# Attention inputs laid out a second time by token rows, tiles loaded in runs of 1,536 bytes

### What does this kernel compute?

```python
# q, k, v, a_re, a_im: (4, 8, 768, 48) float32
mag = np.sqrt(a_re * a_re + a_im * a_im)
scale = np.minimum(mag, 0.999) / (mag + 1e-06)
a_re_n, a_im_n = (a_re * scale, a_im * scale)
for t in range(S):
    new_re = ar * S_re - ai * S_im
    new_im = ar * S_im + ai * S_re
    kv = np.einsum('bhd,bhe->bhde', k[:, :, t], v[:, :, t])
    S_re, S_im = (new_re + kv, new_im)
    y[:, :, t] = np.einsum('bhd,bhde->bhe', q[:, :, t], S_re)
x = y.transpose(0, 2, 1, 3).reshape(3072, 384)
# experts: e = argmax(x @ w_gate + bias[modality]), x = prob[e] * relu(x @ w1[e]) @ w2[e]
# last:    out = (silu(x @ w_gate) * (x @ w_val)) @ w_out
```

### What does the change do?

The host makes a second copy of q, k, v, a_re and a_im, of shape (4, 768, 384), in which the eight heads of a token lie next to one another. The five places of the kernel that load attention tiles read these copies. A tile's line of 384 numbers is then one run of 1,536 bytes in memory, where it was eight runs of 192 bytes. Order, number and size of the loads, their semaphores and the tiles in the core are the same. The arrays in their own layout are passed as before, for the branch.

```diff
-def build(nc, q, k, v, a_re, a_im, modality_id, moe_w_gate, modality_bias, w1, w2,
+def build(nc, q, k, v, a_re, a_im, q_rows, k_rows, v_rows, a_re_rows, a_im_rows, modality_id, moe_w_gate, modality_bias, w1, w2,
           w_gate, w_val, w_out, out):
...
-            hsd = "h s d -> s h d"
-
             def load_a(m, half, parts=(0, 1)):
...
                     for j in parts:
-                        sp.dma_start(aas[m % 2][:, j, b].rearrange("p (h d) -> p h d", h=H),
-                                     (a_re, a_im)[j][b, :, m * P:(m + 1) * P, :].rearrange(hsd)).then_inc(c_aa[m % 2][half], 16)
+                        sp.dma_start(aas[m % 2][:, j, b], (a_re_rows, a_im_rows)[j][b, m * P:(m + 1) * P, :]
+                                     ).then_inc(c_aa[m % 2][half], 16)
...
-                for j, src in enumerate((q, k)):
-                    sp.dma_start(qk[:, m % 2, j, b].rearrange("p (h d) -> p h d", h=H),
-                                 src[b, :, m * P:(m + 1) * P, :].rearrange(hsd)).then_inc(c_in[b], 16)
+                for j, src in enumerate((q_rows, k_rows)):
+                    sp.dma_start(qk[:, m % 2, j, b], src[b, m * P:(m + 1) * P, :]).then_inc(c_in[b], 16)
...
                 for b in range(B):
-                    sp.dma_start(vv[:, m % 2, b].rearrange("p (h d) -> p h d", h=H),
-                                 v[b, :, m * P:(m + 1) * P, :].rearrange(hsd)).then_inc(c_v[m % 2], 16)
+                    sp.dma_start(vv[:, m % 2, b], v_rows[b, m * P:(m + 1) * P, :]).then_inc(c_v[m % 2], 16)
...
             for b in range(B // 2):
-                act_e.dma_start(aa[:, 1, b].rearrange("p (h d) -> p h d", h=H),
-                                a_im[b, :, 0:P, :].rearrange("h s d -> s h d")).then_inc(c_aa[0][0], 16)
+                act_e.dma_start(aa[:, 1, b], a_im_rows[b, 0:P, :]).then_inc(c_aa[0][0], 16)
...
+    for name in ("q", "k", "v", "a_re", "a_im"):
+        x = np.asarray(ins[name])
+        ins[name + "_rows"] = x.transpose(0, 2, 1, 3).reshape(x.shape[0], x.shape[2], -1)
```

### What does the profiler show before the change?

The page is one execution under the profiler, slowest core; times in us unless marked ns, Lnnn a source line. Parts: engine busy times, 40 slices in busy tenths (PEclk is TensorE's granted clock), DMA queues, the critical chain, the costliest instruction groups (busy, mean ns, idle before and its releaser), DMA issues.

```text
span 985.3 us, 15493 instructions
## 1 busy us (share of the span) xinstructions
PE 922.8 (94%) x5986; PEld 881.2 (89%) x5986; DVE 560.0 (57%) x960; ACT 376.5 (38%) x538; POOL 183.1 (19%) x207
## 2 busy tenths in 40 slices
PE   2599999999959999999999999999999999999996
PEld 0477878888849999999999999999999999999995
DVE  5989787746555666666653544445454544445442
ACT  7998997846343445444441010100101110011101
POOL 6335253532853111100000010100101010010101
PEclk9999999999959999999999999999999999999999
DMA  9996864230368977766511010100001010000000
GB/s 176 130 190 97 133 114 65 40 59 1 130 202 282 328 245 239 240 189 186 180 51 52 1 49 1 44 6 25 25 1 49 1 49 1 25 25 1 25 1 24
DMA packets 201782, 90.57 MB, mean 92 GB/s; under 512 B 150479, under 2 KB 196831, under 8 KB 201700
## 3 DMA queue, kind: packets, MB, share of 16 engines
q1 hardware_dynamic: 188772, 62.92, 28.8%
q0 software_dynamic: 4288, 14.18, 4.1%
q10 hardware_dynamic: 8640, 12.39, 3.9%
HBM read 69.72 MB, written 19.72 MB: 91 GB/s over the span
## 4 chain that ended last, share of the span: by engine, by line
PE 86%; ACT 5%; DVE 2%; issue 2%; DMA 2%; POOL 1%; SPq 0%; POOLq 0%; ACTq 0%; DVEq 0%
PE psum L2088 30%; PE psum L2100 15%; PE psum L2039 10%; PE psum L2052 10%; PE psum L1791 4%; PE psum L1800 4%; PE psum L1836 2%; PE psum L1781 2%; PE psum L1817 2%; PE psum L1839 2%; PE psum L1770 1%; PE psum L1772 1%; ACT L1388 1%; PE psum L2009 1%; DMA arena<-in_a_im 1%
## 5 line engine op out<-in xcount | busy, mean ns | idle before, releaser
L2088 PE MATMUL psum<-xT_parts,w_parts 128*128 128x384 f32 x1728 | 318.5, 337 | 1.8 <-issue 1.8
L2088 PEld LDWEIGHTS psum<-xT_parts,w_parts 128*128 128x128 f32 x1728 | 303.9, 188 | 2.1 <-issue 2.1
L1370 DVE TENSOR_TENSOR group_work<-group_work,psum 128x384 f32<-128x384 f32 x96 | 53.3, 555 | 235.2 <-ACT group_work L1748 235.1
L1748 ACT ACTIVATE group_work<-psum 128x384 f32<-128x384 f32 x96 | 47.2, 491 | 364.5 <-PE psum L2088 359.6
L2100 PE MATMUL psum<-w_parts,act_parts 128*128 128x384 f32 x864 | 168.0, 338 | 1.7 <-DVE act_parts L1377 1.6
L2100 PEld LDWEIGHTS psum<-w_parts,act_parts 128*128 128x128 f32 x864 | 152.3, 188 | 4.4 <-DVE act_parts L1377 4.4
L639 POOL DMA_INDIRECT out<-group_work,sorted_id x24 | 23.4, 977 | 535.8 <-ACT group_work L1755 530.9
L2039 PE MATMUL psum<-xT_parts,expert_parts 128*128 128x400 f32 x576 | 118.9, 352 | 1.2 <-DVE expert_parts L1312 1.2
L2052 PE MATMUL psum<-act_parts,expert_parts 128*128 128x400 f32 x576 | 114.9, 344 | 0.0
L2039 PEld LDWEIGHTS psum<-xT_parts,expert_parts 128*128 128x128 f32 x576 | 105.5, 191 | 1.4 <-DVE expert_parts L1312 1.3
L2052 PEld LDWEIGHTS psum<-act_parts,expert_parts 128*128 128x128 f32 x576 | 104.9, 188 | 0.1
(11 more groups left out here) (201 smaller groups left out, 1053.4 us busy)
## 6 DMA issues: line engine op xcount, KB each, us to landing
group_work<-in_w SPq DMA_DIRECT2D x128, 192.0 KB, 3.4
yT_scratch<-group_work ACTq DMA_DIRECT2D x8, 600.0 KB, 5.9
arena<-in_q SPq DMA_DIRECT2D x24, 192.0 KB, 4.1
arena<-in_k SPq DMA_DIRECT2D x24, 192.0 KB, 4.2
arena<-in_v SPq DMA_DIRECT2D x24, 192.0 KB, 4.4
x_scratch<-x_all SPq DMA_DIRECT2D x24, 192.0 KB, 1.9
group_work<-yT_scratch SPq DMA_DIRECT2D x8, 576.0 KB, 3.8
xs_scratch<-group_work POOLq DMA_DIRECT2D x7, 576.0 KB, 5.8
```

The lines of the kernel that those rows point to most:

```text
L1370: link(nc.vector.tensor_tensor(sig[:, w % 2, :], sig[:, w % 2, :], psum[:, w % 2, 0:GW], ALU.mult))
L2088: last = nc.tensor.matmul(psum[:, b, 0:GW], wt[:, i, k, f * P:(f + 1) * P], x_p[:, j, g % 2, k, 0:GW], start=(k == n == 0), stop=(k == KC ...
```

### How fast was the old version?

| what | value |
|---|---|
| median of three runs | 987.01 us (986.48 to 990.14) |
| the profiled execution | 987.05 us, span 985.3 us |
| TensorE (PE) busy | 922.8 us, 94% |
| VectorE / ScalarE / GpSimd busy | 560.0 / 376.5 / 183.1 us |
| DMA packets | 201,782, of these 150,479 under 512 bytes |
| DMA bytes | 90.57 MB |
| queue of SyncE's loads | 62.92 MB, 28.8% of the 16 engines' span |
| chain that ended last | PE 86%, ACT 5%, DVE 2%, issue 2%, DMA 2%, POOL 1% |

### What did the forecast say?

The prediction took the first a_re and a_im load, then ScalarE work, and TensorE from about 50 us, as the limit; 987.0 less 2.5 us (1.8 of it transfer) gave 984.5 us, range 981.5 to 987.3 us.

### Faster or slower?

The kernel needs nearly the same time, 0.3% less.

The kernel with the change took 984.66 us, median of 20 runs (982.77 to 986.63), beside 987.32 us for the kernel before (984.93 to 992.09, 20 runs). The ratio is 0.997 with a 95% interval of 0.9959 to 0.998: 2.96 us less by the ratio, and 2.0 to 4.0 us by its interval. The profiled execution has a span of 983.0 us, where before it was 985.3.

A forecast was written before the change was run, and what follows sets the result against it.

The forecast's parts named there:

- That only the first load is waited for: Attention stage: of its loads only the first tiles of a_re and a_im hold anybody up, one 5.71 us piece.
- The size, 2.5 us: First DMA piece of the chain of waits: 1.8 us from faster transfer, about 2.5 us with quicker issue and completion.
- The transfer term: First four tiles, 0.79 MB: 4.2 us at 187 GB/s against 2.4 us at 328 GB/s, saving 1.8 us.
- The term of about 0.7 us for quicker issue and completion: First load: somewhat quicker issue and completion bring the saving from 1.8 to about 2.5 us.
- The time, 984.5 us: Whole kernel: 987.0 less 2.5 us, as the ScalarE series moves forward whole and nothing else shortens.
- The way to a slower time: Kernel start: earlier VectorE operations meet GpSimd's arena clear and TensorE's stop moves to a worse place for its clock; about 989 us.

### Why was the prediction right?

The main cause: the first four tiles of a_re and a_im, which everything waits for, land 1.9 us earlier, because their 1,536-byte pieces move at about 380 GB/s where 192-byte pieces moved at 187, and this lead is carried to the end. The first ScalarE operation starts at 5.19 us, where it started at 7.09. With these four tiles alone loaded by rows and the other 116 as before, the kernel took 984.79 us (ratio 0.9964, interval 0.9947 to 0.9981); with all loads by rows but SyncE's first two tiles issued after six others, it took 988.17 us (ratio 1.0004, 0.9986 to 1.0021). Against the changed kernel in the same session (985.06 us) that is 3.11 us more, for a first operation that starts 3.53 us later.

- That only the first load is waited for: this held. The waits of the first 100 us show that load alone in both kernels, and the lead is 2.00 us when the first attention rows come out and 2.02 us at the last. Seven eighths of the packets of the attention's loads vanished, and the 216 us between gained nothing. The four first tiles put back to 192-byte pieces, with all others by rows, measured 0.9982 (0.9966 to 0.9997) in one session and 0.9994 (0.9983 to 1.0004) in another, where the kernel before against itself gave 0.9995. The first of these intervals lies clear of 1, so the times alone leave room for a small gain from the later loads. In eight traces of five kernels, with large and small pieces for the later loads, ScalarE's operation near 50 us starts 42.94 to 42.96 us after its first, and the last attention rows come out 215.6 to 215.9 us after the first ones; the few microseconds between differ with TensorE's clock.
- The size, 2.5 us: of its two terms the first came out and the second did not. The transfer term, 1.8 us from four tiles at 187 and at 328 GB/s, measured 1.82 (5.71 to 3.89 us), in part by luck. The 328 GB/s was not the rate of one queue: it was that of all queues together in a slice of the page (between 320.2 and 344.9 us SyncE's queue moved 4.67 of 8.12 MB). The rate rose to about 380, by which the same sum gives 2.1 us. And between 3 and 4.5 us the kernel before had already moved 232 GB/s, not 187. The term of about 0.7 us for quicker issue and completion was mis-sized: ScalarE's first issue became 0.09 us shorter (0.51 to 0.42), and of the whole lead only 0.08 us lies ahead of the DMA piece. SyncE's issues fell from mostly 1.0 to 0.43 us each, but the chain of waits passes through none of them. The trace gives 1.90 us at the start, 0.6 us less than forecast.
- The time, 984.5 us: measured 984.66. It is nearer than the steps deserve. The runs' ratio stands for 2.0 to 4.0 us, and the traced spans differ by 2.3, of which 1.9 to 2.0 are shown to come from the loads. What lies above that, some 0.3 us in the spans and 1 us in the ratio, is no larger than what executions of one kernel differ by. Two traces of the change put the first attention rows at 53.67 and 52.14 us and still end at 983.0 and 983.1 us; from the last attention rows to the end two traces of the kernel before took 713.8 and 715.6 us, where none of the loads that the change touches is left. A further effect of the later loads isn't excluded by the times: with all but the four first tiles by rows, the second interval (0.9983 to 1.0004) leaves up to 1.7 us.
- The way to a slower time, VectorE's first operations beside GpSimd's clear and a worse place for TensorE's clock: the first had no price. GpSimd's long clear ran from 4.37 to 9.59 us in both traces, VectorE's first two operations lay beside it before the change already (7.09 and 8.16 us) and after it (5.19 and 6.26 us), and took 0.96 us each in both. The second exists, and in both directions, but it is not tied to the change alone, as executions of one kernel differ in it. Where, after 40 us, TensorE's clock was at half for 6.8 us, up to between 50.9 and 54.0 us, the stretch from ScalarE's first operation to the first attention rows was 48.3 to 48.6 us: in two traces of the kernel before and one each of the change, of the kernel with only the four first tiles by rows and of the one with all others by rows. Where it was at half for 3.4 us or not at all the stretch was 47.1 us: in another execution of the change, in another of the kernel with all but the four first tiles by rows, and in the kernel with late first tiles. None of the three traces with 192-byte later loads was of the short kind; whether the loads have a part in that stays open.

### What carries over to other kernels?

Before small DMA pieces are made large, list who waits for a load: here 120 tiles became twice as quick to move and the four that open the kernel gave all of the gain that could be shown. The loads that ran ahead of their use cost the engines nothing that could be shown at either piece size; the first ones, which nothing can run ahead of, did. When the expected gain is a few microseconds, follow a lead through the trace at fixed operations, in more than one execution: here the clock moved the first attention rows by 1.4 us, and the stages behind the attention differed by 1.8 us between two traces of one kernel.

### What was not expected of the hardware?

- TensorE's granted clock fell to half, 1.2 GHz, near 44 us in one execution of a kernel and not in another. In one trace of the change it was at half from 44.1 to 50.9 us, in another it stayed at full, 2.4 GHz, from 35.4 us to 60 us; the stretch of kernel up to the first attention rows took 48.48 and 47.09 us. Ahead of that place TensorE had stood still for 2.79 us in the first (until 43.15 us) and for 2.09 us in the second (until 42.99 us). The Trainium skill, page "TensorE: Matmul & The Clock Gate", section "Part 1: The HAM clock gate", says that the moment of the clock's change depends on a phase that doesn't start with the kernel. By that rule executions of one kernel can differ in it, and the traces agree that they do, by 1.4 us here; that the phase is the reason is not shown.
- The row of the granted clock reads 1.00 ahead of its first fall, while the matmuls there ran at half pace: the same pair of matmuls took 1.62 us at 29.67 us and 0.88 us at 34.71 us, with 1.00 in the row for both. The durations are the surer sign.
- A load of 128 x 384 float32 kept SyncE busy for 0.7 to 2.0 us, mostly about 1.0 us, with 192-byte pieces in the first 21 us, and for 0.43 us with 1,536-byte pieces.
- Slow loads issued behind the first ones seem to delay these too: the four first tiles by rows landed after 4.25 us in the one trace with 192-byte loads behind them, and after 3.89 and 3.75 us in the two with large ones.
